# Sums of seven products gathered in PSUM over values that ScalarE puts there, and one output projection per super-block

### What does this kernel compute?

```python
# attention: (4, 8, 768, 64), chunks of 32 queries, 16 keys to the left, 8 to the right, 8 memory keys
x = attention(q, k, v, mem_k, mem_v).transpose(0, 2, 1, 3).reshape(3072, 512)
h = x @ w_in                                   # 512 x 2048
y = (np.maximum(h, 0) + alpha * np.minimum(h, 0)) @ w_out      # 2048 x 512
out = ((y @ w_a) * (y @ w_b)) @ w_out2         # 512 x 1536, 512 x 1536, 1536 x 512
```

### What was edited?

- The order of products is M1, M6, M2, M7, M5, M3, M4 (W_ORDER gives the order of the weight splits). ScalarE copies M1 from x_ps into y_ps, in PSUM (copy_m1), and M6 accumulates there onto it with start=False. ScalarE copies that sum to u2 in SBUF (copy_u2); M5 accumulates on in y_ps and is copied to u4 (copy_u4); M3 accumulates on and gives C12. M2 accumulates on M1 in x_ps and gives C11. M7, then M4, go to z_ps; VectorE adds u4 to M7 for C22 and u2 to M7 + M4 for C21 (add_c22, add_c21).
- C11 and C12: ScalarE copies the w_a block to p, VectorE multiplies it by the w_b block in PSUM. C22 and C21: VectorE's sums, then a multiply from SBUF.
- Two matmuls at the start of pair 0 (open_bank) write to y_ps with start=True, so that later ones accumulate.
- p_all holds all 12 chunks of a super-block. One projection per super-block, of 8 row blocks; each takes its 36 matmuls in three groups of 4 chunks and sums in one bank. Row blocks 4 to 7 come first. The split of p is by row block and group, into p_split with three places (group 1 is split first, then 0 and 2), one row block ahead. ScalarE copies the bank to o_stage (empty_o) and the store follows.
- All output weights are loaded once (load_wo, two DMAs of 2 MB and 1 MB, behind the weights of pair 2), and split once, three in each of the pairs 2 to 5.
- The low parts of ws (pairs 1 on), of yc (super-blocks 1 and 2) and of the output weights are VectorE's; GpSimd keeps those of pair 0 and of super-block 0.
- y of later super-blocks is loaded into wr as two DMAs per part, at row blocks 0 and 3 of the projection; the sums T2 and T4 overwrite inputs, and T1 goes to w_s1. For super-block 0 both parts are loaded at once (load_y_first).

The diff, cut to its core:

```diff
-K_M1, K_M6, K_M2, K_M7, K_M5, K_M4, K_M3 = range(PRODUCTS)
+K_M1, K_M6, K_M2, K_M7, K_M5, K_M3, K_M4 = range(PRODUCTS)
+W_ORDER = (K_M1, K_M2, K_M6, K_M7, K_M5, K_M3, K_M4)
...
             def load_y(s, q):
-                if s == 0 and q == 0:
...
+                if q == 0:
+                    sp.wait_ge(y_stored, 16 * TILES)
+                    sp.wait_ge(ws_lo_done, PRODUCTS * PAIRS2 * s)
                 else:
-                    sp.wait_ge(yc_lo_done, PRODUCTS * (2 * s + 1))
...
+                    sp.wait_ge(yc_lo_done, PRODUCTS * (2 * (s - 1) + 1))
+                for h in range(2):
+                    sp.dma_start(wr[:, 2 * h:2 * h + 2].rearrange("p (h t) c -> p h (t c)", h=1), y_part(s, q, h))\
+                        .then_inc(y_loaded, 16)
...
+                for n in range(first + (2 if s else 1), first + PAIRS2 + 1):
+                    if n < NPAIRS:
+                        load_ab(n)
+                    if n == 2:
+                        load_wo()
+                for u in range(SUBS):
+                    if u == 0 and s + 1 < SUPERS:
+                        load_y(s + 1, 0)
+                    if u == 3 and s + 1 < SUPERS:
+                        load_y(s + 1, 1)
+                    if u == 5 and s + 1 < SUPERS:
+                        load_ab(first + PAIRS2 + 1)
+                    store_out(s * SUBS + u)
...
+                elif k == K_M6:
+                    bank_of = y_ps[mat]
+                    pe.wait_ge(m1_copied, 2 * n + mat + 1)
...
+                elif k == K_M5:
                     bank_of = y_ps[mat]
-                    pe.wait_ge(u2_done, 2 * n + mat + 1)
-                elif k == K_M4:
+                    pe.wait_ge(u2_copied, 2 * n + mat + 1)
+                elif k == K_M3:
                     bank_of = y_ps[mat]
-                    pe.wait_ge(u3_done, 2 * n + mat + 1)
...
-                                  q == 0 and k in (K_M1, K_M6, K_M5))
+                                  q == 0 and k in (K_M1, K_M7))
...
             def copy_m1(n, mat):
                 act.wait_ge(product_done, products(n, K_M1, mat))
+                if n == 0:
+                    act.wait_ge(opened, mat + 1)
+                elif mat:
+                    act.wait_ge(p_done, 4 * (n - 1) + C_12 + 1)
+                else:
+                    act.wait_ge(c_copied, 2 * (n - 1) + 2)
+                nc.scalar.activation(y_ps[mat][:, :], x_ps[mat][:, :], ACT.Copy).then_inc(m1_copied, 1)
...
+            def project(u):
...
+                for g in range(GROUPS):
+                    pe.wait_ge(pl_done, p_split_count(u, g))
+                    if u == 0:
+                        pe.wait_ge(wo_lo_done, CHUNKS * (g + 1))
+                    for c in range(CHUNKS):
...
+                    last.then_inc(projected, 1)
...
+            def hi_p(u, g):
+                act.wait_ge(p_done, p_ready(u, g))
+                if u % SUBS == 0 and g != 1:
+                    act.wait_ge(p_done, 4 * (PAIRS2 * (u // SUBS + 1) - 1) + (C_21 if g else C_22) + 1)
+                if u:
+                    act.wait_ge(projected, GROUPS * (u - 1) + g + 1)
+                nc.scalar.activation(p_split[:, g, 0], p_of(u, g), ACT.Copy).then_inc(ph_done, 1)
...
+                for step in range(STEPS):
+                    u, g = s * SUBS + step // GROUPS, step % GROUPS
+                    if step + GROUPS < STEPS:
+                        hi_p(u + 1, g)
+                    if g == GROUPS - 1:
+                        empty_o(u)
+                    if s + 1 < SUPERS:
+                        for q, i in y_splits(step):
+                            hi_yc(s + 1, q, i)
...
+                    more = n + 1 < NPAIRS
+                    if n and more:
+                        sum_w1(n + 1)
+                        sum_w3(n + 1)
+                    multiply(n, C_11)
+                    if n and more:
+                        lo_ws(n + 1, K_M1)
+                        sum_w2(n + 1)
+                        lo_ws(n + 1, K_M2)
+                        sum_w4(n + 1)
+                    if j == PAIRS2 - 1:
+                        lo_p(s * SUBS, 1)
+                    add_c22(n, 0)
+                    if n and more:
+                        lo_ws(n + 1, K_M6)
+                    add_c22(n, 1)
+                    multiply_sums(n, C_22)
+                    if n and more:
+                        lo_ws(n + 1, K_M7)
+                    for chunk in wo_splits(n):
+                        lo_wo(chunk)
+                    multiply(n, C_12)
...
+                    add_c21(n, 1)
+                    multiply_sums(n, C_21)
+                    if more:
+                        lo_ws(n + 1, K_M4)
+                lo_p(s * SUBS, 2)
```

More of the change, by code:

```diff
@@ L190, in attention_mlp_kernel @@
         y_stored = sem("y_stored")
+        y_first = [sem(f"y_first{i}") for i in range(2)]
         y_loaded = sem("y_loaded")
@@ L220, in attention_mlp_kernel @@
         o_done = sem("o_done")
-        out_stored = sem("out_stored")
-        last_dve_done = sem("last_dve_done")
+        out_stored = [sem(f"out_stored{i}") for i in range(2)]
         def slot(n):
@@ L284, in w_source @@
                     K_M4: wr[:, 3], K_M3: wr[:, 1]}[k]
[L286 to L296, removed]
-        def p_of(big, m):
-            at = 4 * (big % 2)
-            return p_ring[:, at:at + 4, m * P:(m + 1) * P]
@@ new lines, in y_source, with c_place, c_bank, c_product @@
+        def y_source(s, q, block):
+            y, t1 = y_raw(s, q)
+            return {Y_B11: y[0], Y_B22: y[3], Y_B21: y[2], Y_T2: y[3], Y_T3: y[1], Y_T1: t1[:, :], Y_T4: y[2]}[block]
+        def c_place(n, c):
+            chunk, half = {C_11: (0, 0), C_12: (0, 1), C_22: (1, 1), C_21: (1, 0)}[c]
+            return p_all[:, 2 * (n % PAIRS2) + chunk, half * HALF2:(half + 1) * HALF2]
+        def c_bank(c, mat):
+            return {C_11: x_ps, C_22: z_ps, C_12: y_ps, C_21: z_ps}[c][mat]
+        def c_product(c):
+            return {C_11: K_M2, C_22: K_M7, C_12: K_M3, C_21: K_M4}[c]
@@ L432, in _ @@
+            for i in range(2):
+                sp.wait_ge(out_stored[i], 16 * SUPERS * SUBS // 2)
         @block.gpsimd
@@ L516, in _ @@
[L516 to L533 removed]
+                    .then_inc(ws_lo_first, 1)
@@ L536, in _ @@
+            lo_ws(K_M2)
+            lo_yc(1, Y_T4)
+            for k in W_ORDER[2:]:
+                lo_ws(k)
         @block.tensor
@@ L1052, in _ @@
[L1052 to L1067 removed]
+                    elif more:
+                        hi_ws(n + 1, K_M1)
+                        hi_ws(n + 1, K_M2)
+                        hi_ws(n + 1, K_M6)
+                        hi_ws(n + 1, K_M7)
@@ new lines, in _ @@
+                    if more:
+                        lo_ws(n + 1, K_M5)
+                    if j == PAIRS2 - 1:
+                        lo_p(s * SUBS, 0)
+                    add_c21(n, 0)
+                    if more:
+                        lo_ws(n + 1, K_M3)
+                    add_c21(n, 1)
+                    multiply_sums(n, C_21)
+                    if more:
+                        lo_ws(n + 1, K_M4)
+                lo_p(s * SUBS, 2)
+                for step in range(STEPS):
+                    u, g = s * SUBS + step // GROUPS, step % GROUPS
+                    if step + GROUPS < STEPS:
+                        lo_p(u + 1, g)
+                    if s + 1 < SUPERS:
+                        for q, i in y_sums_at(step):
+                            sum_y(s + 1, q, i)
+                        for q, i in y_splits(step):
+                            lo_yc(s + 1, q, i)
```

578 lines of the change are left out of this document (263 added, 315 removed).

### Where does the old version spend its time?

The page is one execution under the profiler, slowest core; times in us unless marked ns, Lnnn a source line. Parts: engine busy times, 40 slices in busy tenths (PEclk is TensorE's granted clock), DMA queues, the critical chain, the costliest instruction groups (busy, mean ns, idle before and its releaser), DMA issues.

```text
span 1297.9 us, 19455 instructions
## 1 busy us (share of the span) xinstructions
PE 1225.7 (94%) x6584; PEld 1108.2 (85%) x6584; DVE 913.7 (70%) x1474; ACT 556.1 (43%) x1450; POOL 515.3 (40%) x408
## 2 busy tenths in 40 slices
PE   7788999999999999999999989977999977999999
PEld 6778999999999999999998768866887866887887
DVE  7886777777777777777667675766685766675754
ACT  6755555555555555554323332323232324332321
POOL 1676333322333323332025663446462545543520
PEclk9988999999999999999999999988999989999999
DMA  6443211222112221120111220123211123221101
GB/s 252 119 124 113 80 56 56 79 67 84 55 55 79 63 88 55 55 80 19 58 65 37 86 85 13 66 81 97 82 50 49 65 69 94 68 79 49 49 17 65
DMA packets 31119, 94.15 MB, mean 73 GB/s; under 512 B 3152, under 2 KB 7248, under 8 KB 28752
## 3 DMA queue, kind: packets, MB, share of 16 engines
q1 hardware_dynamic: 26832, 87.05, 20.4%
q10 hardware_dynamic: 4224, 6.29, 1.3%
HBM read 80.75 MB, written 12.58 MB: 72 GB/s over the span
## 4 chain that ended last, share of the span: by engine, by line
PE 71%; DVE 14%; issue 5%; DMA 4%; ACT 3%; POOL 2%; DVEq 0%; ACTq 0%; SPq 0%
PE bank L540 12%; PE bank L542 12%; PE bank L541 12%; PE bank L547 6%; PE bank L548 6%; PE bank L546 6%; PE bank L759 4%; PE bank L760 4%; PE bank L761 4%; DVE pl L1322 2%; POOL ws L493 2%; DVE g_hi L1128 2%; PE bank L585 2%; DVE g_raw L1124 1%; DMA y_in<-y_dram 1%
## 5 line engine op out<-in xcount | busy, mean ns | idle before, releaser
L493 POOL TENSOR_TENSOR ws<-wr,ws 128x512 fp32r<-128x512 f32 x108 | 154.8, 1450 | 206.2 <-ACT ws L976 206.2
L546 PE MATMUL bank<-yc,ws 128*128 128x512 f32 x504 | 197.0, 391 | 6.3 <-DVE u L1262 2.7
L548 PE MATMUL bank<-yc,ws 128*128 128x512 f32 x504 | 196.2, 389 | 0.0
L547 PE MATMUL bank<-yc,ws 128*128 128x512 f32 x504 | 196.2, 389 | 0.0
L1124 DVE SCALAR_TENSOR_TENSOR g_raw<-relu_neg,neg_al,g_raw 128x384 f32<-128x384 f32 x128 | 93.2, 728 | 145.5 <-ACT relu_neg L855 145.3
L854 ACT ACTIVATE g_raw<-bank 128x384 f32<-128x384 f32 x128 | 62.8, 490 | 277.7 <-PE bank L542 264.3
L448 POOL TENSOR_TENSOR v_lo<-u_raw,v_hi 128x256 fp32r<-128x256 f32 x53 | 41.6, 784 | 274.9 <-ACT v_hi L800 274.9
L759 PE MATMUL bank<-wo,ph 128*128 128x512 f32 x288 | 118.3, 411 | 33.3 <-DVE pl L1322 32.9
L976 ACT ACTIVATE ws<-wr 128x512 fp32r<-128x512 f32 x108 | 64.5, 626 | 147.0 <-DVE wr L1237 59.8
L546 PEld LDWEIGHTS bank<-yc,ws 128*128 128x128 f32 x504 | 94.6, 188 | 29.6 <-issue 5.8
L760 PE MATMUL bank<-wo,ph 128*128 128x512 f32 x288 | 116.3, 404 | 0.0
(11 more groups left out here) (125 smaller groups left out, 3296.2 us busy)
## 6 DMA issues: line engine op xcount, KB each, us to landing
u_raw<-units SPq DMA_DIRECT2D x53, 576.0 KB, 3.7
wr<-w_ab SPq DMA_DIRECT2D x18, 1024.0 KB, 4.8
w_raw<-w_out SPq DMA_DIRECT2D x36, 256.0 KB, 2.7
u_early<-units SPq DMA_DIRECT2D x11, 576.0 KB, 8.8
y_dram<-y_stage ACTq DMA_DIRECT2D x8, 768.0 KB, 3.8
y_in<-y_dram SPq DMA_DIRECT2D x6, 1024.0 KB, 6.8
out<-o_acc SPq DMA_DIRECT2D x24, 256.0 KB, 2.0
w_raw<-w SPq DMA_DIRECT2D x16, 256.0 KB, 2.8
```

Of the source, the lines that this page charges most:

```text
L493: nc.gpsimd.tensor_tensor(ws[:, k, 1], w_source(k), ws[:, k, 0].bitcast(F32), ALU.subtract)\
L546: nc.tensor.matmul(out_ap, w_hi, m_hi, start=first, stop=False, skip_group_check=True)
L547: nc.tensor.matmul(out_ap, w_hi, m_lo, start=False, stop=False, skip_group_check=True)
L548: return nc.tensor.matmul(out_ap, w_lo, m_hi, start=False, stop=True, skip_group_check=True)
```

### How long did it take before?

| | before |
|---|---|
| median of the runs | 1297.59 us |
| the profiled execution | 1299.71 us |
| its span, first to last instruction | 1297.9 us |
| TensorE matmuls busy | 1225.7 us (94%) |
| VectorE busy | 913.7 us (70%) |
| ScalarE busy | 556.1 us (43%) |
| GpSimd busy | 515.3 us (40%) |
| mean granted TensorE clock | 0.982 |

### What did the forecast say?

TensorE's waits bound the second MLP: 55.9 us above its clean cadence, mostly late p splits. Removing 55.9 with 6.2 staying or new gains 49.7: 1250.0 for the profiled execution, 1248 for the median, range 1238 to 1268.

### What happened to the run time?

The edit saved 3.5% of the run time.

| | before | after |
|---|---|---|
| median of the runs | 1297.49 us (four runs) | 1251.87 us (1250.83 to 1253.78, four runs) |
| the profiled execution | 1299.71 us | 1251.75 us |
| its span | 1297.9 us | 1250.0 us |
| mean granted TensorE clock | 0.982 | 0.990 |

The ratio after to before is 0.9651, with a 95% interval of 0.9632 to 0.967: 45.6 us less. The forecast was 1248.0, range 1238 to 1268.

The account below looks back on a forecast made before the run.

Parts of the forecast that it names:

- The cadence and the stage: Second MLP: 2376 matmuls at 0.227 us each, 539.2 us, with 55.9 us above that for rearranging to win.
- (c): Pairs' sums in PSUM: ScalarE's copy of 0.60 us leaves 0.27 us of slack at direct hand-overs, cost 0.
- (a): Projections: output weights loaded once, projections merged; the queue behind the long waits goes, and y's loads cost 0.
- (b): Projection starts: waits of 1.7 and 2.38 us go, except in the first block, where 1.3 us stays.
- rival B: Projections: a late y load replaces the w_out wait; one load 16 us, 1264, both 32 us, 1280; chance 0.12.
- A: Pairs' direct hand-overs: ScalarE's copy into PSUM takes 1.2 us, making 36 hand-overs late; 16 us, 1264; chance 0.10.
- (d): Pairs: splits move from GpSimd to VectorE, whose operations take 0.69 us with GpSimd idle; nothing late in a plain pair.
- C: Pairs: VectorE becomes the bound if operations with two SBUF inputs stay slow; 111 us, about 1359; chance 0.04.
- (f): Last first-MLP tile: three waits on g_lo, 1.6 us together, may shrink; taken as 0, bounds -1.5 to +2.
- D: Pairs: short idle at hand-overs drops the clock once per pair; 50 us, no change at 1298; chance 0.04.

Follow-up runs that it names:

- the second mending: Kernel after, with pair 1's weights in their own buffer, output weights split four a pair in pairs 2 to 4, p's first split behind M5's copy: 1246.50 us.
- the fourth edit: Kernel after, with the splits and sums of the next super-block's y four steps earlier in the projection: 1252.68 us, ratio 0.9669.
- the first mending: Kernel after, with the low parts of the first super-block's y moved from GpSimd to VectorE in the last first-MLP tile: 1250.95 us, ratio 0.9659.

### Why was the prediction right, and where it was off?

**The cadence and the stage.** The stage was to take 539.2 + 2.1 + 6.2 = 547.5 us. It ran from 698.75 to 1246.43 plus one cadence, 547.9. The cadence came out at 0.2267 instead of 0.227 (0.7 us less in 2376 matmuls), and the waits at 6.9 instead of 6.2; 538.6 + 2.1 + 6.9 closes with the 547.9 within 0.3.

**What stays, term by term.** The gaps, each less one cadence:

| place | predicted | measured |
|---|---|---|
| pair 1, M1 and M6 | 0.3 + 0.7 | 1.17 |
| pair 1, M3 behind the copy of M5 | 1.9 with restart | 1.84 + 0.08 |
| pair 2, weights beside 3 MB of output weights | 1.0 (0 to 3) | 0 |
| pairs 3 to 5 | 0.6 | 0 + 0 + 1.60 |
| first projection's start | 1.3 | 1.37 |
| two openers | 0.45 | 0.45 |
| further restarts and small gaps | - | 0.42 |
| sum | 6.2 | 6.9 |

Two of these terms were wrong, by 1.0 us each and against each other; that the sum came out close owes something to luck. In pair 2 the output weights cost TensorE nothing. The page's DMA rows of the kernel after (KB each, median us to landing), with y's row below them:

```profile
wo_head_raw<-w_out SPq DMA_DIRECT2D x1, 2048.0 KB, 10.2
wo_tail_raw<-w_out SPq DMA_DIRECT2D x1, 1024.0 KB, 13.2
...
wr<-y_dram SPq DMA_DIRECT2D x8, 512.0 KB, 4.4
```

Issued at about 728 us, they landed within 13.2 us, by 742, and SP issued the next pair's weights only at 745.23. My lower bound, 0, was the case. In pair 5 VectorE and ScalarE in order of time:

```profile
809.74 0.69 DVE L1321 TENSOR_TENSOR w_s<-wr 128x512 f32<-128x512 f32 x1 [5.92 <-DMA wr<-w_ab]
```
```profile
809.74 1.15 ACT L1015 ACTIVATE ws<-wr 128x512 fp32r<-128x512 f32 x2 [2.05 <-DMA wr<-w_ab]
813.00 1.15 ACT L1015 ACTIVATE ws<-wr 128x512 fp32r<-128x512 f32 x2 [2.10 <-DVE wr L1329]
814.06 0.61 ACT L1058 ACTIVATE p_split<-p_all 128x512 fp32r<-128x512 f32 x1
814.58 1.06 ACT L1044 ACTIVATE u<-bank 128x512 f32<-128x512 f32 x2
```

Pair 5 began at about 800.1 (its M3 was due at 813.70, 60 matmuls after the start), so the weights landed 9.7 us into the pair, not 7.1. VectorE's splits of output weights, which stand ahead of the last split of a pair's weights, had delayed the load. ScalarE waited for the sum, split twice, then split p, and only then copied M5 (814.58); TensorE stood until 815.30. My walk of the queues in step (c) was a walk over a plain pair. For the pair where output weights, the next pair's weights and p's first split all stand in the queues I wrote up to 0.3 us and did not walk it: there the working failed, by 1.3 us. Taking the output weights out of pair 5 and p's split from in front of the copy removes this wait, as the second mending shows; it made both changes at once, so their shares are not known.

**(a) The queue of y and w_out, 40.6 us.** Right in place and mechanism, and near in size. The earlier trace rows had waits of 5.30 and 6.21 us; nothing of them is left, and taking either load away from the kernel before removes them too, but for a wait of 1.12 us. Some 4 of the 40.6 us were not this queue's: the wait of 1.60 us at the start of group 1 stays when no y is loaded, once in each block, and belongs with the starts of (b). The sum doesn't notice, since both go. The y load's slack was greater than my 3.5 us, since it takes 4.4 us and not 6.8 to 8.6: the time of a transfer was read from rows in which another load stood beside it. No error of the sum came of that, but too high a chance for rival B and the miss of the fourth edit.

**(b) The starts.** Right: only the first block's waits, and 1.21 us with a late restart stand against the 1.3. The other two blocks start without a gap. The profile names no releaser for the wait ("issue"); VectorE's rows in order of time do, three splits of output weights and then, ending 0.10 us before TensorE's start at 822.23, the split of p:

```profile
818.44 1.89 DVE L1309 TENSOR_TENSOR wo_tail<-wo_tail_raw,wo_tail 128x512 fp32r<-128x512 f32 x3
...
821.45 0.68 DVE L1377 TENSOR_TENSOR p_split<-p_all,p_split 128x512 fp32r<-128x512 f32 x1
```

**(c) The sums in PSUM, 0 us.** Right. The source lines' view of the kernel after gives the copy (min/median/max ns of one, from and to):

```profile
L1030 ACT ACTIVATE bank<-bank x36: 535/582/582, 700.6 to 1165.3; 128x512 f32<-128x512 f32 x36
```

0.582 us for the copy from PSUM to PSUM, 0.60 for that to SBUF. The Trainium skill (ScalarE: Activation LUTs, Step-by-step) says that ScalarE writes faster to PSUM; the trace agrees in the sign, with a difference of 0.02 us that decides nothing here. The slack was 0.42 us and not 0.27: from the 0.56 between the copy's end and the next product I had taken one cadence and 0.06 for a signal, and what counts is the 0.15 from the copy's end to the matmul. A's mechanism exists, as the spare copies show; its condition, a copy of 1.2 us, didn't hold. That nothing was lost is shown; what the sums in PSUM and the single projection gained, each by itself, is not, since no run takes one of them out of the kernel after.

**(d) VectorE.** Right: 0.69 us for operations with two SBUF inputs as soon as GpSimd is idle. C is refuted by the row of L1334.

**(f) The last first-MLP tile, taken as 0.** Its waits on g_lo went from three (1.6 us together) to five (2.0); with a restart behind each it is some 1.0 us longer, within the bound of 2 I had given. y's low parts on VectorE instead of GpSimd take four of them away. VectorE's conversion ahead of g_lo, in the kernel after beside one of GpSimd's splits and in the kernel of the first mending without it:

```profile
645.06 1.42 DVE L1191 CAST g_hi<-g_raw 128x384 fp32r<-128x384 f32 x1
```
```profile
646.01 0.36 DVE L1177 CAST g_hi<-g_raw 128x384 fp32r<-128x384 f32 x1
```

The subtraction for g_lo behind it takes 1.52 and 0.56 us. So GpSimd's splits beside VectorE's work are the cause, and they stretch this operation of one SBUF input too, which the prediction, counting only operations with two, leaves out.

**The sum against the measurement.** The profiled execution was forecast at 1250.0 and took 1251.75: 1.4 us because the stage starts at 698.75 instead of 697.38 (1.0 of it the last tile), 0.4 in the stage. The median was forecast at 1248 and came out at 1251.87. The further 2.1 us are my own correction: the profiled execution of before lay 2.1 above its median, and I carried that over, but the one of after lies at its median (1251.75 and 1251.87). Such a distance is the scatter of one execution and not a property of the kernel.

**D and the clock.** Right that no short wait in every pair brings the clock down. Wrong was my sentence that only waits above 5 us are followed by the low level; see the last section.

### What carries over to other kernels?

When a stage is bound by TensorE, count its matmuls at the clean cadence, list what lies above it gap by gap, and find for each long gap the queue in which a late transfer stands ahead of work that isn't late: taking away either of the two wins most of it, so their gains must not be added. An accumulation handed over through ScalarE in PSUM costs nothing as long as the copy and its signals fit into the matmuls of the other half, and its whole delay beyond that; measure the slack with a spare copy. Walk the queues not only for the plain pair but for the one in which all side work meets, since the last waits of this kernel were there and at the start.

### What did the runs show of the hardware that I had not expected?

The granted clock fell after waits much shorter than 5 us. TensorE in order of time in the kernel with y's steps earlier, and the stretch by the columns of the earlier trace rows:

```profile
738.84 0.60 PE L569 MATMUL bank<-yc,ws 128*128 128x512 f32 x1 [1.95 <-ACT u L1044]
739.23 0.63 PE L570 MATMUL bank<-yc,ws 128*128 128x512 f32 x1
739.66 0.63 PE L571 MATMUL bank<-yc,ws 128*128 128x512 f32 x1
```
```profile
738.00:745.00 7.00, 6.16 (x20) 4.96 (x21) 5.01 (x9) 2.92 (x6) 0.00 (x0) 0.76 0.48 176
```

After a wait of 1.95 us the starts are 0.43 us apart, the 1.2 GHz level, for 3.4 us; that costs about 1.6 us. The same 3.4 us of low level followed waits of 2.11 us (two spare copies), 2.13 (one spare copy), 2.37 (before without new y) and 3.90 (low parts on GpSimd). It did not follow the 2.38 us wait of the earlier trace rows in the kernel before, nor those of 1.68 and 1.44 us in the kernel after. At 774 to 782 us the kernel before has its granted clock at 1.00:

```profile
774.00:782.00 8.00, 8.00 (x36) 6.59 (x37) 4.28 (x6) 2.31 (x4) 3.30 (x3) 1.00 0.60 197
```

Nor did it follow a wait of 2.36 us (before without new output weights) or one of 1.95 us (low parts on GpSimd, pair 1's other wait), as long as the one above. So a wait of about 2 us may cost nearly twice its length, or may not: its length alone doesn't decide it in these runs. Why one of 2.37 was followed by the low level and one of 2.38 was not stays open; no run was made to tell it.

The y load, taken for 6.8 us, took 5.0 us and 4.4 in the median when the queue held no other load, with half the size per DMA; the two causes, the size and the free queue, were not told apart.
